# Delta-rule attention on TensorE: heads exchanged in half of the token layout, products alternating on the array's corners, and a new order of the group

**Profile.** One profiled execution on the slowest core, in us unless ns is written; L12 is line 12 of the kernel. 1 busy time (PEld: TensorE's weight loads), 2 busy tenths in 40 slices (PEclk: granted clock), 3 DMA queues, 4 the chain that ended last, 5 costly groups with the idle time before them and its releaser, 6 DMA issues.

```text
span 2343.3 us, 41609 instructions
## 1 busy us (share of the span) xinstructions
PE 2225.7 (95%) x16734; PEld 1865.2 (80%) x16734; DVE 673.8 (29%) x1216; ACT 512.7 (22%) x940; POOL 473.0 (20%) x399
## 2 busy tenths in 40 slices
PE   4899888899999999999999999999999999999996
PEld 4777688688888888888888888888888888788885
DVE  6754564332212222222212222222222222211111
ACT  2334334211211121121121112112112111322221
POOL 1222123200201231031131123013102211422321
PEclk7798877899999999999999999999999999999998
DMA  9344422000100020020001002002000100100000
GB/s 151 60 75 68 67 40 60 28 20 9 48 19 9 13 59 8 6 63 9 9 29 38 9 4 66 5 9 63 9 4 25 47 9 4 54 14 13 13 20 20
DMA packets 159496, 74.94 MB, mean 32 GB/s; under 512 B 128304, under 2 KB 145712, under 8 KB 159408
## 3 DMA queue, kind: packets, MB, share of 16 engines
q1 hardware_dynamic: 157392, 68.91, 13.3%
q10 hardware_dynamic: 2016, 4.72, 0.6%
HBM read 67.22 MB, written 6.39 MB: 31 GB/s over the span
## 4 chain that ended last, share of the span: by engine, by line
PE 77%; DMA 2%; issue 1%; SPq 1%; DVE 0%; ACT 0%; POOL 0%; ACTq 0%; DVEq 0%; POOLq 0%
PE mbank L1091 32%; PE mbank L1105 32%; PE mbank L1262 9%; PE mbank L1277 4%; DMA stage<-in_moe_w_dram 2%; SPq L881 1%; DVE h_lo L995 0%; POOL weights L937 0%; ACT h_hi L969 0%; ACT weights L983 0%; DVE x_lo L1224 0%; DVE stage L1240 0%; DVE scaled L1012 0%; DVEq L840 0%; DVE scaled L1235 0%
## 5 line engine op out<-in xcount | busy, mean ns | idle before, releaser
L1091 PE MATMUL mbank<-x_hi,weights 128*128 x2304 | 712.7, 391 | 13.8 <-DVE h_lo L995 12.3
L1105 PE MATMUL mbank<-h_hi,weights 128*128 128x512 f32 x2304 | 709.5, 389 | 0.0
L995 DVE SCALAR_TENSOR_TENSOR h_lo<-mbank,h_hi 128x512 fp32r<-128x512 f32 x384 | 265.6, 692 | 972.8 <-ACT h_hi L969 972.7
L1091 PEld LDWEIGHTS mbank<-x_hi,weights 128*128 128x128 f32 x2304 | 433.5, 188 | 106.8 <-DVE h_lo L995 11.4
L1105 PEld LDWEIGHTS mbank<-h_hi,weights 128*128 128x128 f32 x2304 | 432.7, 188 | 89.7
L969 ACT ACTIVATE h_hi<-mbank 128x512 fp32r<-128x512 f32 x384 | 229.5, 598 | 1202.9 <-PE mbank L1091 1202.9
L1091 PE MATMUL mbank<-x_lo,weights 128*128 x1152 | 449.7, 390 | 0.0
L1105 PE MATMUL mbank<-h_lo,weights 128*128 128x512 f32 x1152 | 448.2, 389 | 0.0
L933 POOL TENSOR_TENSOR acc<-acc,scaled 128x512 f32 (+1 forms) x126 | 160.2, 1299 | 1009.2 <-DVE scaled L1012 1009.2
L1091 PEld LDWEIGHTS mbank<-x_lo,weights 128*128 128x128 f32 x1152 | 216.9, 188 | 45.5
L1105 PEld LDWEIGHTS mbank<-h_lo,weights 128*128 128x128 f32 x1152 | 216.4, 188 | 45.2
(11 more groups left out here) (129 smaller groups left out, 1459.0 us busy)
## 6 DMA issues: line engine op xcount, KB each, us to landing
stage<-in_moe_w_dram SPq DMA_DIRECT2D x64, 192.0 KB, 6.9
p_wide<-p_rows SPq DMA_DIRECT2D x48, 256.0 KB, 3.1
stage<-in_moe_w_dram SPq DMA_DIRECT2D x84, 128.0 KB
k_pad<-in_k_dram SPq DMA_DIRECT2D x12, 384.0 KB, 6.7
k_rows<-in_k_dram SPq DMA_DIRECT2D x24, 192.0 KB, 5.0
q_pad<-in_q_dram SPq DMA_DIRECT2D x12, 384.0 KB, 6.8
v_raw<-in_v_dram SPq DMA_DIRECT2D x24, 192.0 KB, 4.5
out_dram<-stage SPq DMA_DIRECT2D x24, 192.0 KB
```

Of the source, the lines that this page charges most:

```text
L995: dve.scalar_tensor_tensor(h_lo[:, f % RING], banks[f % 2][:], 0.0, h_hi[:, f % RING].bitcast(F32), ALU.max, ALU.subtract).then_inc(low_h, 1)
L1091: mm = pe.matmul(banks[f % 2][:], w[:, k, f], x[:, tile], start=first, stop=(k == K - 1 and x is x_lo))
L1105: mm = pe.matmul(banks[2 + K * s + k][:], w[:, f, cols], h[:, f % RING], start=(f == 0 and w is w2_hi and h is h_hi), stop=(f == FC - 1 an ...
```

**Timings so far.**

| what | value |
|---|---|
| profiled execution | 2345.07 us |
| span of its trace | 2343.3 us |
| TensorE busy | 2225.7 us, 95% |
| TensorE weight load busy | 1865.2 us, 80% |
| VectorE busy | 673.8 us, 29% |
| ScalarE busy | 512.7 us, 22% |
| GpSimd busy | 473.0 us, 20% |
| mean granted TensorE clock | 0.958 |

**Computes.**

```python
def _attn_ref(q, k, v, beta):               # q, k, v: (4, 8, 768, 48)
    k_n = k / (np.linalg.norm(k, axis=-1, keepdims=True) + 1e-06)
    state = np.zeros((B, H, D, D))
    for t in range(S):
        y[:, :, t] = np.einsum('bhd,bhde->bhe', q[:, :, t], state)
        v_old = np.einsum('bhde,bhd->bhe', state, kt)
        state = state + bt * np.einsum('bhd,bhe->bhde', kt, vt - v_old)
    return y
def _moe_ref(x, w_gate, w1, w2):            # x: 3072 x 384, 8 experts, 384 -> 1024 -> 384
    P = softmax-like exp(x @ w_gate - max), 8 rounds of row and column scaling
    return sum over e of P[:, e:e+1] * (relu(x @ w1[e]) @ w2[e])
def _moe2_ref(x, w1, w2, w3, w_out):
    return (((x @ w1) * (x @ w2)) @ w3) @ w_out
```

**Patch.** In quad 1 the two heads of a pair exchange their token halves: head h of quad b has its tokens in half h XOR b, while its features stay in half h. Products between features and tokens of the two quads then fall on all four 64 x 64 corners of TensorE, and the loops alternate between quads. The loads of v, k rows and beta are issued per quad. The state term of y is made right after the residual, into two banks of its own, so preparation has two banks in place of four. Keys of group g + 2 are turned in the second chunk of group g, around its write, and their grams follow the state growth. Folds are spread over 11 places in each of three groups.

```diff
-SUBTRACT0 = (4, 6)
-UPDATE0 = (14, 16)
-SUBTRACT1 = (18, 20)
+SUBTRACT0 = (3, 4)
+UPDATE0 = (13, 14)
+SUBTRACT1 = (17, 18)
...
-        prep_bank, v3_bank, v3o_bank = banks[2:6], banks[6], banks[7]
+        y_bank, prep_bank, v3_bank, v3o_bank = banks[2:4], banks[4:6], banks[6], banks[7]
...
+        def steps(kind, g, n):
+            return [(kind, g, i) for i in range(n)]
+
+        ORDER = steps("kt", 0, TURN) + steps("kw", 0, WIDE) + steps("qt", 0, TURN) + steps("qw", 0, WIDE)
+        ORDER += steps("kt", 1, TURN) + steps("kw", 1, WIDE)
         for g in range(GROUPS):
-            ORDER += [("compose", g, COMPOSE)] + [("logits", g - 1, 1)] * (g > 0) + [("x", (g, 0), 2)] + [("back", g - 1, 1)] * (g > 0) + [("x", (g, 1), 2)]
-            ORDER += [("queries", g + 1, TURN + WIDE)] * (g + 1 < GROUPS) + [("keys", g + 2, TURN + WIDE)] * (g + 2 < GROUPS)
-        ORDER += [("logits", GROUPS - 1, 1), ("back", GROUPS - 1, 1)]
-        AT = {(kind, g): sum(n for _, _, n in ORDER[:i]) for i, (kind, g, _) in enumerate(ORDER)}
-
-        def at_k(g):
-            return AT["keys", g]
-
-        def at_q(g):
-            return AT["queries", g]
-
-        def at_t(g):
-            return AT["compose", g]
+            nxt, nxt2 = g + 1 < GROUPS, g + 2 < GROUPS
+            ORDER += steps("t", g, COMPOSE) + steps("logits", g - 1, 1) * (g > 0)
+            ORDER += steps("x", (g, 0), 2) + steps("back", g - 1, 1) * (g > 0)
+            ORDER += (steps("kt", g + 2, TURN) + steps("kw", g + 2, WIDE)) * nxt2 + steps("x", (g, 1), 2)
+            ORDER += (steps("qt", g + 1, TURN) + steps("qw", g + 1, WIDE)) * nxt
+        ORDER += steps("logits", GROUPS - 1, 1) + steps("back", GROUPS - 1, 1)
+        AT = {step: i for i, step in enumerate(ORDER)}
+
+        def after(kind, g, i=0):
+            return AT[kind, g, i] + 1
+
+        def bank_of(kind, g, i=0):
+            return prep_bank[AT[kind, g, i] % 2]
+
+        def tokens(h, b):
+            return HEADS[h ^ b]
+
+        def feats(h):
+            return slice(HEADS[h].start, HEADS[h].start + D)
...
-                        sp.dma_start(dst[h * HALF:(h + 1) * HALF, c * PAIRS:(c + 1) * PAIRS], src[h, g, c],
-                                     allow_slow_non_contiguous=src is beta_in).then_inc(loaded, 16)
+                        for b in range(QUADS):
+                            sp.dma_start(dst[tokens(h, b), c * PAIRS + b * QP:c * PAIRS + (b + 1) * QP],
+                                         src[h, g, c][:, b * QP:(b + 1) * QP],
+                                         allow_slow_non_contiguous=src is beta_in).then_inc(loaded, 16)
...
+            def written(g, c):
+                for b in range(QUADS):
+                    act.wait_ge(write_done, TURNS * g + QUADS * c + b + 1)
+                    act.copy(delta[:, b].rearrange("q p d -> q (p d)"), banks[b][:, 0:QP * D]).then_inc(write_ready, 1)
+
+            def read(g, c):
+                for b in range(QUADS):
+                    act.wait_ge(y_done, TURNS * g + QUADS * c + b + 1)
+                    for i in range(B // QUADS):
+                        one = y_bank[b][:, i * PARTS * HALF:(i + 1) * PARTS * HALF]
+                        ins = act.copy(y[:, b * (B // QUADS) + i].rearrange("q i (j d) -> q j i d", d=D // PARTS),
+                                       one.rearrange("q (j i d) -> q j i d", i=PARTS, d=D // PARTS))
+                    ins.then_inc(y_ready, 1)
...
-            def grams(at, j, par):
-                out = bank(at, TURN + j)
-                for i in range(8):
-                    for head in HEADS:
-                        feats = slice(head.start, head.start + D)
-                        both = k_turned[par][feats, 8 * j + i].rearrange("q (x t) -> q x t", x=2)
-                        for x in range(2):
-                            rows = slice(head.start + x * BLK, head.start + (x + 1) * BLK)
-                            mm = pe.matmul(out[rows, i * CHUNK:(i + 1) * CHUNK], both[:, x], both[:, ::-1] if x else both,
-                                           start=True, stop=True)
-                mm.then_inc(made, 1)
-
-            def products(at, j, par):
-                out = bank(at, TURN + j)
-                for i in range(8):
-                    for head in HEADS:
-                        feats = slice(head.start, head.start + D)
-                        mm = pe.matmul(out[head, i * CHUNK:(i + 1) * CHUNK], k_turned[par][feats, 8 * j + i],
-                                       q_turned[feats, 8 * j + i], start=True, stop=True)
-                mm.then_inc(made, 1)
+            def grams(g, c, par):
+                pe.wait_ge(copied, after("kt", g, TURN - 1))
+                out = [bank("kw", g, QUADS * c + b) for b in range(QUADS)]
+                for i in range(QP):
+                    for b in range(QUADS):
+                        for h in range(2):
+                            both = k_turned[par][feats(h), c * PAIRS + b * QP + i].rearrange("q (x t) -> q x t", x=2)
+                            for x in range(2):
+                                first = tokens(h, b).start + x * BLK
+                                mm = pe.matmul(out[b][first:first + BLK, i * CHUNK:(i + 1) * CHUNK], both[:, x],
+                                               both[:, ::-1] if x else both, start=True, stop=True)
+                        if i == QP - 1:
+                            mm.then_inc(made, 1)
...
+            def products(g, c, par):
+                pe.wait_ge(copied, after("qt", g, TURN - 1))
+                out = [bank("qw", g, QUADS * c + b) for b in range(QUADS)]
+                for i in range(QP):
+                    for b in range(QUADS):
+                        for h in range(2):
+                            slot = c * PAIRS + b * QP + i
+                            mm = pe.matmul(out[b][tokens(h, b), i * CHUNK:(i + 1) * CHUNK], k_turned[par][feats(h), slot],
+                                           q_turned[feats(h), slot], start=True, stop=True)
+                        if i == QP - 1:
+                            mm.then_inc(made, 1)
...
+            def product(out, j, lhs, rhs, start=True, stop=True):
+                return pe.matmul(out[:, j * D:(j + 1) * D], lhs, rhs, start=start, stop=stop)
+
+            def residual(g, c, par):
+                for b in range(QUADS):
+                    pe.wait_ge(state_ready, TURNS * g + QUADS * c + b + 1)
+                for j in range(QP):
+                    for b in range(QUADS):
+                        for h in range(2):
+                            mm = product(banks[b][tokens(h, b)], j, k_turned[par][feats(h), c * PAIRS + b * QP + j],
+                                         state[feats(h), b, j])
+                        if j == QP - 1:
+                            mm.then_inc(resid_done, 1)
+
+            def write(g, c):
+                for b in range(QUADS):
+                    pe.wait_ge(resid_ready, TURNS * g + QUADS * c + b + 1)
+                    for j in range(QP):
+                        for half in HEADS:
+                            mm = product(banks[b][half], j, t_turned[half, c * PAIRS + b * QP + j], delta[half, b, j])
+                    mm.then_inc(write_done, 1)
+
+            def read_state(g, c):
+                for b in reversed(range(QUADS)):
+                    if GROUP * g + c:
+                        pe.wait_ge(y_ready, TURNS * g + QUADS * c - QUADS + b + 1)
+                    for j in range(QP):
+                        for h in range(2):
+                            mm = product(y_bank[b][HEADS[h]], j, q_turned[feats(h), c * PAIRS + b * QP + j], state[feats(h), b, j],
+                                         start=(j == 0), stop=False)
+                    if b == 1:
+                        mm.then_inc(state_read, 1)
+
+            def read_delta(g, c):
+                pe.wait_ge(masked, GROUP * g + c + 1)
+                pe.wait_ge(state_read, GROUP * g + c + 1)
+                pe.wait_ge(write_ready, TURNS * g + QUADS * c + QUADS)
+                for j in range(QP):
+                    for b in range(QUADS):
+                        for h in range(2):
+                            mm = product(y_bank[b][HEADS[h]], j, gates[tokens(h, b), c * PAIRS + b * QP + j], delta[tokens(h, b), b, j],
+                                         start=False, stop=(j == QP - 1))
+                        if j == QP - 1:
+                            mm.then_inc(y_done, 1)
+
+            def grow(g, c):
+                pe.wait_ge(*k_there(g))
+                for j in range(QP):
+                    for b in range(QUADS):
+                        for h in range(2):
+                            mm = product(banks[b][feats(h)], j, k_rows[g % AHEAD][tokens(h, b), c * PAIRS + b * QP + j],
+                                         delta[tokens(h, b), b, j])
+                        if j == QP - 1:
+                            mm.then_inc(upd_done, 1)
+
             def body(g, par, nxt, nxt2):
```

(177 more changed lines are left out.)

157 lines of the change are left out of this document (73 added, 84 removed).

**Effect.** Faster: a run takes 0.72% less time than it did.

The changed kernel takes 2332.57 us, the median of 4 runs (2326.81 to 2333.45), against 2347.89 us for the kernel before, measured beside it. The ratio is 0.9928, with a 95% interval of 0.9912 to 0.9943: faster by 0.7%, some 15 us.

A forecast was written before the change was run, and what follows sets the result against it. TensorE sets the attention's pace, its products bound mostly by weight loads. Minus 6 (corners), minus 13 (order) and plus 12 (two banks) gave about 7 us less, to 2340 us, range 2320 to 2354 us.

The forecast's parts named there:

- corners minus 6: Attention products on four corners: 1 to 2 ns saved on some 3,800 products, 4 to 8 us.
- order minus 13: Attention: state term and turned keys fill 7.9 us of delta waits; 10 to 15 us with the clock.
- two banks plus 12: Attention preparation: two banks instead of four add waits for ScalarE copies, at most 15 us, plus a delta-copy wait.
- bound by weight loads: TensorE's attention products: pace follows weight columns, read as mostly weight loads, which alternation does not shorten; 4 to 8 us.
- The other possibility: Attention products: corners really raise the pace to 24 ns, some 20 us more, giving 2322 us; no separate chance given.
- the forecast waits: Grams and query products: next pair waits for both ScalarE copies, about 1.3 us twice in each of six groups.

The follow-up runs named there:

- new banks: The changed kernel with heads not exchanged and both moves (early state term, early keys) put back, against the kernel before: 2363.55 us, ratio 1.0048.

**Why the forecast time was right and its sum was not.**

The forecast was 2340 us, within 2320 to 2354 us, faster by over 0.2% with a chance of 0.58. Measured were 2332.57 us. The direction and the range held, but of the sum (corners minus 6, order minus 13, two banks plus 12) only the size of the last term was near, and adding the terms was itself a mistake. That the time came out near is in good part luck: with the sizes measured one at a time (corners minus 27, moves minus 24, new banks plus 11) the same sum gives some 2308 us, below the range. Two terms that were too small and a sum that counts the same gain twice cancelled.

**The main cause.** The gain comes from two parts that stand in for each other: products on four corners of TensorE's array (the exchanged heads), and the moves (early state term and early keys). With neither, that is with y's own banks, two preparation banks, loops over both quads and the new places of folds and VectorE's steps alone, the kernel takes 2363.55 us, ratio 1.0048. The corners added to that give 2331.39 us (0.9933), the moves added to it 2334.68 us (0.9945), and both, which is the change, 2332.57 us (0.9928). So the corners are worth 1.15% alone, some 27 us, the moves 1.03%, some 24 us, and whichever comes second adds 0.05% or 0.17%, less than the intervals resolve. With the heads exchanged but one quad finished before the other, at 26 ns a residual record in place of 15 ns, the kernel took 2328.05 us, again no worse than the change. Part of what comes first only pays for those remaining parts, 0.48%, some 11 us, and the rest is the gain of the change, 0.7%, some 15 us.

**The step that the products are bound by weight loads, which alternating corners does not shorten, so that the corners are worth only 6 us: wrong.** With the exchange the records of the residual, of y's delta term, of the growth and of the key-query products (a record is one entry of TensorE in the trace, two for each product) went from about 30, 30, 25 and 31 ns to about 15, 15, 13 and 15 ns; with the heads not exchanged, and all loops as in the change, those of the residual and of y's delta term were back at 30 ns. From these figures each corner took a record in some 60 ns either way, two corners at 30 ns and four at 15 ns. I had fitted the pace to the number of weight columns, and that fit could not tell one serial line of weight loads from a corner that has to be free before it is used again. The runs speak for the second; whether loading or multiplying holds the corner, they do not show. The grams, on more places of the array and at 16 ns for 64 moving columns, already hinted at it. The Trainium skill, page "TensorEngine Tiling (Array Packing)", section "Key Properties", states that different tiles can load weights and multiply in parallel; this trace agrees, with 30 ns on two corners and 15 ns on four.

**The other possibility, that the corners do raise the pace and bring 20 us more: half right.** The pace of 15 ns was even better than the 24 ns of that alternative, and the gain comes where nothing else has taken the slack: with the moves put back, the corners lowered TensorE's busy time from 304.8 to 259.0 us over the same part of the attention, raised its idle time from 50.7 to 63.0 us, and lowered the time by some 27 us. Beside the moves, the busy time fell by 23.8 us (290.9 to 267.1 us), idle time rose by 10.8 us (44.6 to 55.4 us), the granted clock went from 0.88 to 0.80, and the medians differ by 2.1 us; the traces differ by more, 11.0 us, as the one without the exchange lies 8.4 us above its median. In the old order, where y shares the residual's banks, the corners took 31.5 us off the busy time and put 25.4 us onto idle time, and the gain was 0.35%.

**The step that the new order hides waits and brings 13 us: the size was off, it is conditional, and hidden waits are the smaller part.** Without corners the moves bring some 24 us; in the traces this part of the attention is 20.0 us shorter, of which 6.0 us are idle time of TensorE (50.7 to 44.6 us) and 14.0 us busy time (304.8 to 290.9 us) for the same products, at a granted clock of 0.88 instead of 0.84. Beside the corners they bring nothing: with both moves put back idle time rose by 7.6 us and busy time fell by 8.0 us, with a granted clock of 0.84 instead of 0.80. With the state term alone put back the kernel took 2330.37 us. With the keys alone put back it was even at 2324.74 us, though VectorE waited 57.0 us for the grams again, so that wait did not set the time of the kernel with corners.

**The step that two preparation banks cost 12 us, by waits for ScalarE's copies: the size was near, the way is shown only in part.** Two banks in the old kernel, and nothing else, gave 2356.73 us, 9.1 us more. But its waits for those copies were only 3.6 us and its idle time did not grow (39.2 against 38.9 us); its busy time did, by 11.1 us. In the changed kernel the forecast waits are there, 6.2 us for gates and 4.8 us for grams.

**What stays open.** Why the second part adds nothing is seen only in part. The traces, one of each kernel, show that idle time and slower work take the place of what it saves, at a granted clock of 0.80. With 154 extra records in the waits of groups 3 to 5 the clock there was 0.84 instead of 0.75 and the time stayed at 2332.75 us. So the clock moves with the balance, and it is not shown to be its cause. It is not shown either which of the two moves makes the 24 us in the kernel without corners, nor why two banks in the old kernel make its work slower, and neither the fold places nor the new places of VectorE's subtractions and updates were tried alone.

**What to carry to other kernels.**

When a change joins several parts that attack the same engine's time, a sum of terms is not a forecast: take the parts out one by one and all at once, since here each could be removed without loss, and only the removal of both showed what they were worth. Small products that use at most half of the array's rows and columns are worth laying out so that four corners take turns (15 ns a record here in place of 30); but look at what a loop over two halves must wait for, because in the old order 25.4 us of new idle time ate most of the 31.5 us saved. Banks taken from a buffer are a real price (9.1 us here for two of four), to be set against the gain.

**What the runs showed of the hardware that was not expected.**

- 64 x 64 corners of TensorE that alternate among four give float32 records (64 weight columns, 48 moving columns) at 15 ns, and at 30 ns when they alternate between the two on the diagonal, though the row groups alternate in both. With 48 weight columns it is 13 and 24 ns.
- The granted clock in the attention was 0.88 in the kernel without exchange and 0.80 in the changed one: faster products on the same work came with a lower clock, at idle times of 44.6 and 55.4 us.
- With 154 extra records in the waits of three groups the granted clock there was 0.84 instead of 0.75, and the time was unchanged.
- The granted clock of the same code differed between two executions, 0.57 and 1.00 from 30 to 94 us, and TensorE got through about as many records there, 963 and 992.
